# Longer filler matmuls in the prologue of a fused linear attention and feed-forward kernel

**Trace summary.** How to read it: one execution, slowest core, us unless ns; L and a number is a source line. 1 busy time by engine, 2 the same in 40 slices (tenths; PEclk the granted TensorE clock), 3 DMA queues, 4 the chain that set the end, 5 groups by cost and what they waited for, 6 DMA issues and landing times.

```text
span 1127.9 us, 17409 instructions
## 1 busy us (share of the span) xinstructions
PE 1110.7 (98%) x6604; PEld 1062.5 (94%) x6604; DVE 449.5 (40%) x1017; ACT 307.8 (27%) x651; POOL 227.5 (20%) x226
## 2 busy tenths in 40 slices
PE   8999999999999999999999999999999999999997
PEld 7889899999899998999999999999999999999997
DVE  4655455554555554555543332222222222222221
ACT  2124322222222222222222443222222222222222
POOL 4545622222222222222210462010101010101000
PEclk7579999999999999999999999999999999999999
DMA  7204211111111111111101240000000000000000
GB/s 158 71 22 120 70 22 22 22 22 23 23 23 35 30 22 24 22 22 22 22 1 43 78 129 5 1 22 1 22 1 22 3 19 5 16 9 12 14 8 24
DMA packets 101701, 34.69 MB, mean 31 GB/s; under 512 B 76657, under 2 KB 101618, under 8 KB 101618
## 3 DMA queue, kind: packets, MB, share of 16 engines
q1 hardware_dynamic: 101618, 33.57, 12.0%
HBM read 28.84 MB, written 4.72 MB: 30 GB/s over the span
## 4 chain that ended last, share of the span: by engine, by line
PE 96%; DVE 2%; issue 1%; ACT 0%; DMA 0%; POOL 0%; SPq 0%; DVEq 0%; ACTq 0%
PE up L974 55%; PE acc L1017 26%; PE ps_t L923 3%; PE ps_y L952 3%; PE ps_y L955 1%; PE ps_y L948 1%; PE ps_t L911 1%; PE ps_t L912 1%; PE up L1041 1%; PE acc L952 1%; PE up L955 1%; DVE y L731 1%; PE ps_t L965 1%; PE up L923 0%; DVE x_lo L737 0%
## 5 line engine op out<-in xcount | busy, mean ns | idle before, releaser
L974 PE MATMUL up<-x_hi,w_hi 128*128 128x384 f32 x1152 | 402.9, 350 | 0.7 <-DVE x_lo L737 0.7
L974 PE MATMUL up<-x_lo,w_hi 128*128 128x384 f32 x1152 | 387.4, 336 | 0.0
L974 PE MATMUL up<-x_hi,w_lo 128*128 128x384 f32 x1152 | 387.1, 336 | 0.0
L751 DVE TENSOR_TENSOR hid<-up,hid 128x384 f32<-128x384 f32 x192 | 107.1, 558 | 353.9 <-PE up L974 353.9
L974 PEld LDWEIGHTS up<-x_hi,w_hi 128*128 128x128 f32 x1152 | 216.8, 188 | 11.0 <-DVE x_lo L737 1.1
L974 PEld LDWEIGHTS up<-x_lo,w_hi 128*128 128x128 f32 x1152 | 217.4, 189 | 0.0
L974 PEld LDWEIGHTS up<-x_hi,w_lo 128*128 128x128 f32 x1152 | 217.0, 188 | 0.0
L545 ACT CAST h_hi<-hid 128x384 fp32r<-128x384 f32 x192 | 98.8, 514 | 384.6 <-DVE hid L751 384.6
L539 ACT ACTIVATE hid<-up 128x384 f32<-128x384 f32 x192 | 94.6, 493 | 261.9 <-PE up L974 261.9
L756 DVE TENSOR_TENSOR h_lo<-hid,h_hi 128x384 fp32r<-128x384 f32 x192 | 122.5, 638 | 73.3 <-ACT h_hi L545 71.5
L1017 PE MATMUL acc<-h_hi,w_hi 128*128 128x384 f32 x288 | 103.4, 359 | 0.0
(11 more groups left out here) (141 smaller groups left out, 1269.1 us busy)
## 6 DMA issues: line engine op xcount, KB each, us to landing
raw<-in_r SPq DMA_DIRECT2D x22, 192.0 KB, 2.8
raw<-in_k SPq DMA_DIRECT2D x22, 192.0 KB, 3.4
raw<-in_v SPq DMA_DIRECT2D x22, 192.0 KB, 3.6
out<-raw SPq DMA_DIRECT2D x7, 576.0 KB, 3.0
y<-in_moe_w_gate SPq DMA_DIRECT2D x12, 192.0 KB, 2.7
y<-in_moe_w_val SPq DMA_DIRECT2D x12, 192.0 KB, 3.1
y<-in_moe_w_out SPq DMA_DIRECT2D x12, 192.0 KB, 3.4
raw<-in_moe_w_gate SPq DMA_DIRECT2D x12, 192.0 KB, 2.6
```

What stands on the lines that cost most here:

```text
L751: dve.tensor_tensor(hid[:, n % 2, :], up[(2 * n + 1) % 3][:, 0:TB], hid[:, n % 2, :], ALU.mult).then_inc(hid_done, 1)
L974: last = pe.matmul(out_ap, lhs, rhs, start=(done == 0), stop=(done == total - 1))
```

**Starting point.**

| what | us |
|---|---|
| median of the timed runs | 1111.69 |
| the timed runs | 1111.34, 1111.69, 1127.48 |
| span of the profiled execution | 1127.9 |
| TensorE matmuls busy in it | 1110.7 (98%) |
| VectorE busy | 449.5 (40%) |
| ScalarE busy | 307.8 (27%) |
| GpSimd busy | 227.5 (20%) |

**Reference program.**

```python
B, H, S, D = 4, 8, 768, 48            # d_model 384, d_ff 1536, 3072 tokens
for t in range(S):
    kt, vt, rt = k[:, :, t], v[:, :, t], r[:, :, t]
    cur = einsum('bhd,bhe->bhde', u[None] * kt, vt)
    y[:, :, t] = einsum('bhd,bhde->bhe', rt, state + cur)
    state = w[None, :, :, None] * state + einsum('bhd,bhe->bhde', kt, vt)
x = y.transpose(0, 2, 1, 3).reshape(B * S, H * D)
xn = x / sqrt(mean(x * x, axis=-1, keepdims=True) + 1e-06) * rms_g
g = xn @ w_gate
x = (g * sigmoid(g) * (xn @ w_val)) @ w_out
out = (sigmoid(x @ w2_gate) * (x @ w2_val)) @ w2_out
```

**Change tried.** In `outputs`, for the 15 units of the prologue, the filler is issued twice instead of once, and each is 256 columns wide instead of 96 (its right side is the whole tile of constants, identity and mask). Both write the same place, columns 0 to 255 of one of two PSUM banks, of which the unit's increment overwrites the first 96.

```diff
                 if early(i, a):
-                    warm_up(1, increment_of(i, a)[:, 0:2 * D], ident, ident[:, 0:2 * D])
+                    warm_up(2, up[1 + a % 2][:, 0:2 * P], ident, cst[:, :])
```

**Outcome.** New time over old: 1.0043, so close to no change.

The kernel after takes 1115.14 us, the median of runs from 1113.18 to 1118.47; measured beside it, the kernel before takes 1111.78 us. The ratio is 1.0043, with a 95% interval of 1.0028 to 1.0058: a slowdown of under half a per cent.

The account below looks back on a forecast made before the run. At full clock VectorE, GpSimd and handshakes were taken to bound the prologue at some 2.5 us a unit; of 10 us added filler most would hide in waits, leaving 0 to 5 us on 1111.7: 1114 us, range 1107 to 1125.

Parts of the forecast that it names:

- the sum: Prologue, 15 units: larger fillers add 0.66 us a unit, 10 us in all, at full clock; 19 us at half clock.
- the median run has the full clock through the prologue: Prologue: the profiled span is 16 us above the median, so the median run was taken to be at full clock.
- the rival case: Prologue: median run partly at half clock, fillers lift it all, 15 units of 2.4 us, about 1109 us; no separate chance.
- The cost of the fillers at the full clock: Prologue units: two passes of about 0.11 us replaced by eight, 0.88 us, adding 0.66 us a unit.
- VectorE, GpSimd and their handshakes set a unit of some 2.5 us: Prologue at full clock: these engines, not TensorE, set the unit; VectorE is busy 2.0 us a unit.
- TensorE's own unit with the change, forecast at 2.4: Prologue at full clock: TensorE's work a unit goes from 1.77 to 2.4 us, still under 2.5.
- most of the filler falls into waits: Prologue: most filler time falls while TensorE waits for masks, a part does not; 0 to 5 us on top of 1111.7.
- the slower case comes up less: Half-clock executions become rarer as longer streams keep the clock up; if it still falls and stays down, 1147 us.

**Why the prediction came out right, and where its reasoning did not.**

The forecast was 1114 us, 0 to 5 us above the kernel before and well within 2%. The median is 1115.14 us, 3.4 us above the median before and 4.8 us by the ratio of 1.0043. That the sum was right to a microsecond is luck: two errors of it cancel. Too much of the fillers' time was taken to be hidden in waits, and a loss of the clock that the change takes away was not in the sum.

**The main cause.** The larger fillers cost TensorE time, and at the full clock most of that is on the path: of the 8.7 us that they add in 13 units, 5.8 us show. The prologue was timed from the scores of the second unit (the product of its turned keys and queries) to the scores of the last, in traces that have the full clock in that stretch:

| fillers per unit | filler on TensorE, us a unit | 13 units, us | a unit, us |
|---|---|---|---|
| one of 96 columns (before) | 0.30 | 28.08 | 2.16 |
| one of 256 | 0.54 | 28.66 | 2.20 |
| two of 256 (the change) | 0.97 | 33.87 | 2.61 |
| three of 256 | 1.40 | 38.50 | 2.96 |

The 8.7 us are 13 times 0.67 us. The first 0.24 us a unit (one filler of 256) is nearly free: 0.6 of 3.1 us. From there on most of it shows: 5.2 of 5.6 us for the second filler, 4.6 of 5.6 for the third. In the kernel before, VectorE and ScalarE led the chain of waits at the ends of two chunks, from 24.0 to 31.66 us and from 33.45 to 41.08; after the change they lead it once, from 27.2 to 33.4 us, and TensorE leads the rest.

**What gives part of it back.** Near its median the kernel before loses the full clock at 41 us, behind a wait of TensorE for 0.94 us, and has it back at about 51.5 us. From the last unit's scores to the scores in the feed-forward part that follow the same chain of VectorE and ScalarE, it needs 16.10 us (41.08 to 57.18); after the change, at the full clock, 13.30 us (46.67 to 59.97), although two more sets of the larger fillers lie in it. The balance of the two traces is 0.2 us less at the start, 5.8 more in the 13 units and 2.8 less at the end, together +2.8 us; the spans differ by 2.6 us (1109.9 and 1112.5). One execution of the kernel before that keeps the clock at 1.000 was also timed, at 1107.74 us, and two at 0.998, at 1107.83 and 1107.89; against these the change costs some 7.4 us, and the ratio is a mean over both kinds. With the larger fillers in the first four units only, the late fall of the clock came back, and the kernel took 1113.53 us.

**Step by step.**

- That the median run has the full clock through the prologue, inferred from the profiled span being 16 us over the median: right up to 41 us, wrong for the last 10 us of half clock. That some half clock was left in the median run was held to be the rival case; it is true for the end of the prologue. The 1109 us given for that rival do not follow from its numbers: 15 units of 2.4 instead of 3.54 us take 17 us off 1127.9 and leave 1111.
- The cost of the fillers at the full clock, 0.66 us a unit: right, 0.67 measured (0.97 less 0.30).
- That VectorE, GpSimd and their handshakes set a unit of some 2.5 us: this is the term that was mis-sized, and the step that failed. A unit of the kernel before measures 2.16 us on average at the full clock, and that is not one pace: TensorE sets it but for the ends of the chunks. The 2.5 fits the 16 us between the profile and the median spread over the 15 units (3.54 less 1.07), as if the median run had no half clock left. TensorE's own unit with the change, forecast at 2.4, measures 2.34 us in the first chunk and 2.56 where the state is multiplied in. So it lies above the 2.16 us and not under the pace of the others.
- That most of the filler falls into waits: wrong in consequence. A third does, 2.9 of 8.7 us.
- That the slower case comes up less, because longer streams keep the clock up: no run after took more than 1118.47 us, where five of twelve before took 1127.48 to 1129.12. For the end of the prologue the traces agree with the reason: with one filler of 96 the clock fell at 41 us in the execution near the median; with one and with two of 256 it did not fall in the prologue. For the long executions they do not show it. In the profile ahead the clock falls at some 12.1 us, before the first filler that the change alters: the passes of `scores` start 0.30 us apart (11.93 and 12.23 us) and the filler 0.36 us behind them (12.59), where both are 0.21 at the full clock. In the repeat of that kernel it falls within the first such filler, at some 12.5 us. The traces also part earlier, at the eight turnings at 6.61 us, ahead of everything that was edited: these take 1.06 us in the two long executions of the kernel before, and in those without filler and with three of 256; 1.94 us in all the other traces. After the first kind of start the clock fell at 12 us with one filler of 96, at 18 us with none, and with three of 256 it did not fall in the prologue.

The Trainium skill, in "TensorE: Matmul & The Clock Gate", section "What's actually happening", says that "the default state is throttled, and activity releases the throttle." The traces agree in part: the clock fell to 0.50 behind a wait of 0.94 us and rose again among the feed-forward products, which began at 48.01 us. But a mark of busy alone did not bring it back: without fillers TensorE was marked busy for 5.00 of 5 us, from 35 to 40 us, at 0.50.

What stays open: the single effects of the columns and of the wait before the fall were not separated. A wait of that length is not enough by itself: after the change TensorE waits for 0.94 us up to 52.34 us, behind the last of the prologue, and again up to 59.97 us, and the clock stays full. No trace of the kernel after with the start of the long executions was taken, so how the change keeps them away is not shown. Nor was one of the kernel before with the full clock to the very end.

**What to carry to other kernels.**

A filler that keeps TensorE's clock up is free only as far as the engine waits, so size it by the wait that is left at the full clock: here 0.24 us a unit more was nearly free and 0.67 was not. Read that wait from a trace at the same clock as the median run; a profile 16 us above the median describes another execution. And a change that alters the clock moves time in places that it does not touch, so compare the traces stretch by stretch before crediting one cause. See also whether the traces were alike ahead of the edit: here they parted before it.

**What the runs showed of the hardware.**

TensorE can be marked busy nearly all the time and still stay at 0.50: in the profile ahead it was marked busy for 44.84 of the 45 us from 15 to 60 us, all of them at 0.50. The clock rose there 5.2 us after the start of the feed-forward products (64.75 to 70.0 us), and 3.5 us after it in the execution of the kernel before near its median (48.01 to 51.5).

The granted clock of the windows can mislead at the very start: in the kernel after it reads 1.00 from 0 to 10 us, yet the eight turnings at 6.61 us take 1.94 us there, and 1.06 us in the execution shown ahead. These are the rows of the execution ahead and then of the kernel after:

```profile
6.61 1.06 PE L1050 MATMUL up<-cst,y 128*128 128x128 f32 x8 [1.01 <-DVE y L658]
```

```profile
6.61 1.94 PE L1050 MATMUL up<-cst,y 128*128 128x128 f32 x8 [0.76 <-DVE y L658]
```

With three fillers of 256 columns TensorE lost 6.9 us more than after the change at the start of passes of the loop (8.8 against 1.9 us of waits put down to issue), hundreds of microseconds behind the edit. Two such gaps, of 2.35 and 1.98 us, end at 275 and 279 us, around the load of a chunk. Whether the place of the code or the time of the loads makes them was not tried.
